# Two MLPs behind a mixing layer: clamp from PSUM in the first 16 chunks, low parts on GpSimd, mixing steps spread anew

## What was changed

In the first 16 chunks (`direct`) VectorE clamps h to [-1, 1] straight from PSUM, ScalarE squares 0.5c+0.5, and the maximum is written back into the same PSUM bank, from which the high and low parts are made; the bank is then free only after the low part. ScalarE's relu of these chunks goes. GpSimd makes all low parts of the weights instead of VectorE. The mixing and softmax steps have other slots, `mid` runs at slots 4, 4, 5 instead of 4, 5, 6 (one later on VectorE in SECOND runs), the blocks of the next input are moved before the store, and the tails of the last tile are turned and added on VectorE instead of being folded by a matmul. All runs still have 8 chunks.

```diff
-        MID_AT = (4, 5, 6)
+        MID_AT = (4, 4, 5)
...
+                self.direct, self.c0 = direct, 0
...
+            def act(self, q):
+                return hidden[q % 4] if self.direct else act_full[q % 2]
...
-                Half(FIRST, ahead, 0, n0, end=ended, attention=mixing(mixed, 2, (1, 2, 3))),
-                Half(SECOND, now, 0, n0 + HC, attention=mixing(mixed, 5, (0, 1, 2, 4, 5, 6))),
-                Half(FIRST, ahead, 1, n0 + 2 * HC, flip=mixed if mixes else None, flip_at=2,
-                     attention=mixing(mixed, 11, (0, 1))
-                     + (attend(soft, SOFTMAX, (3, 4, 6, 6, 7, 7), exp=5) if softens else [])),
-                Half(SECOND, now, 1, n0 + 3 * HC, mid=ahead, turn=mixed if mixes else None, turn_at=(2, 3),
-                     attention=mixing(soft, 0, (0, 1))),
+                Half(FIRST, ahead, 0, n0, end=ended, attention=mixing(mixed, 2, (1, 3))),
+                Half(SECOND, now, 0, n0 + HC, attention=mixing(mixed, 4, range(8))),
+                Half(FIRST, ahead, HC, n0 + 2 * HC, flip=mixed if mixes else None, flip_at=1,
+                     attention=mixing(mixed, 12, (0,))
+                     + (attend(soft, SOFTMAX[:4], (3, 4, 6, 7), exp=5) if softens else [])),
+                Half(SECOND, now, HC, n0 + 3 * HC, mid=ahead, turn=mixed if mixes else None, turn_at=(2, 3),
+                     attention=(attend(soft, SOFTMAX[4:], (0, 0)) if softens else []) + mixing(soft, 0, (1, 2))),
...
-            Half(FIRST, Tile(0, 0), 0, 0, sums=SECOND, new_weights=True,
-                 attention=attend(TILE1, SOFTMAX[2:], (0, 0, 0, 0)) + attend(TILE1, PRODUCTS, range(1, 8)),
-                 turn=TILE1, turn_products=tuple(zip((4, 5, 6, 7), PRODUCTS)),
+            Half(FIRST, Tile(0, 0), 0, 0, direct=True, sums=SECOND, new_weights=True,
+                 attention=attend(TILE1, SOFTMAX[2:], (1, 1, 2, 2)) + attend(TILE1, PRODUCTS[:5], range(3, 8)),
+                 turn=TILE1, turn_products=tuple(zip((5, 6, 7), PRODUCTS)),
                  splits=((0, 1, 2), (1, 1, 3), (3, 2, 0), (4, 2, 1), (5, 2, 2), (6, 2, 3), (7, 3, 0))),
-            Half(FIRST, Tile(0, 0), 1, HC, sums=SECOND, new_weights=True,
-                 turn=TILE1, turn_at=(3, 4), turn_products=tuple(zip((0, 1, 2), PRODUCTS[4:])),
-                 attention=attend(TILE2, SOFTMAX, (2, 3, 6, 6, 7, 7), exp=5),
+            Half(FIRST, Tile(0, 0), HC, HC, direct=True, sums=SECOND, new_weights=True,
+                 turn=TILE1, turn_at=(4, 5), turn_products=tuple(zip((0, 1, 2, 3), PRODUCTS[3:])),
+                 attention=attend(TILE1, PRODUCTS[5:], (0, 1)) + attend(TILE2, SOFTMAX, (2, 3, 6, 6, 7, 7), exp=5),
                  splits=((0, 3, 1), (1, 3, 2), (2, 3, 3), (4, 4, 0), (5, 4, 1), (6, 4, 2), (7, 4, 3))),
             Half(FIRST, TILE1, 0, 2 * HC, mid=Tile(0, 0), mid_sums=SECOND,
-                 attention=attend(TILE2, MIXING[0:2], (6, 7)),
-                 splits=((0, 5, 0), (1, 5, 1), (3, 5, 2), (7, 5, 3))),
+                 attention=attend(TILE2, MIXING[0:4], (1, 3, 6, 7)),
+                 splits=((0, 5, 0), (1, 5, 1), (2, 5, 2), (3, 5, 3), (6, 6, 0), (7, 6, 1))),
             Half(SECOND, Tile(0, 0), 0, 3 * HC, new_weights=True,
-                 attention=attend(TILE2, MIXING[2:10], range(8)),
-                 splits=tuple((q, 6 + q // PARTS, q % PARTS) for q in range(2 * PARTS))),
-            Half(FIRST, TILE1, 1, 4 * HC, flip=TILE2, flip_at=2,
-                 attention=attend(TILE2, MIXING[10:], (0, 1, 2)) + attend(TILE3, SOFTMAX, (3, 4, 6, 6, 7, 7), exp=5)),
-            Half(SECOND, Tile(0, 0), 1, 5 * HC, new_weights=True, mid=TILE1, turn=TILE2, turn_at=(2, 3),
-                 attention=attend(TILE3, MIXING[:2], (0, 1))),
+                 attention=attend(TILE2, MIXING[4:12], range(8)),
+                 splits=((0, 6, 2), (1, 6, 3), (2, 7, 0), (3, 7, 1), (4, 7, 2), (5, 7, 3))),
+            Half(FIRST, TILE1, HC, 4 * HC, flip=TILE2, flip_at=1,
+                 attention=attend(TILE2, MIXING[12:], (0,)) + attend(TILE3, SOFTMAX[:2], (3, 4), exp=5)),
+            Half(SECOND, Tile(0, 0), HC, 5 * HC, new_weights=True, mid=TILE1, turn=TILE2, turn_at=(3, 4),
+                 attention=attend(TILE3, SOFTMAX[2:], (0, 0, 0, 0)) + attend(TILE3, MIXING[:2], (1, 2))),
...
+                if s + 2 < TILES:
+                    move_blocks(s + 2, s % 2)
                 if s >= 1:
                     store(s - 1, (s - 1) % 2, (s - 1) // 2)
-                if s + 2 < TILES:
-                    move_blocks(s + 2, s % 2)
...
-            pool.wait_ge(identity_ready, 1)
...
+            pool.wait_ge(att_step, steps_before(1))
+            for at, (lo, raw, hi) in enumerate(((up_lo, raw_up, up_hi), (up_tail_lo, raw_up_tail, up_tail_hi))):
+                pool.wait_ge(weights_hi, at + 1)
+                nc.gpsimd.tensor_tensor(lo[0][:, 0:P], raw[0][:, 0:P], hi[0][:, 0:P].bitcast(FP32),
+                                        ALU.subtract).then_inc(first_lo, 1)
+            for piece in range(2 * PIECES):
+                m, c, i = piece // PIECES, piece % PIECES, piece % 2
+                skip = P if piece == 0 else 0
+                cols, chunks = slice(c * PF + skip, (c + 1) * PF), slice(c * PC, (c + 1) * PC)
+                for part, (lo, raw, hi) in enumerate((
+                    (up_lo[m][:, cols], raw_up[i][:, skip:PF], up_hi[m][:, cols]),
+                    (up_tail_lo[m][:, cols], raw_up_tail[i][:, skip:PF], up_tail_hi[m][:, cols]),
+                    (down_lo[m][:, chunks, :], raw_down[i][:, :, 0:P], down_hi[m][:, chunks, :]),
+                    (down_tail[m][:, chunks, TAIL:P], raw_down[i][:, :, P:D], down_tail[m][:, chunks, 0:TAIL]),
+                )):
+                    pool.wait_ge(weights_hi, piece * PARTS + part + 1)
+                    nc.gpsimd.tensor_tensor(lo, raw, hi.bitcast(FP32), ALU.subtract).then_inc(weights_lo, 1)
...
                 if n >= 4:
-                    pe.wait_ge(act_ready, n - 3)
-                bank, c = hidden[q % 4], ph.h * HC + q
+                    pe.wait_ge(act_lo_ready if (ph if q >= 4 else before).direct else act_ready, n - 3)
+                bank = hidden[q % 4]
...
-            def fold_tails():
...
+            def turn_tails():
                 pe.wait_ge(last_tail_ready, 1)
                 for j in range(J):
-                    bank, jj = hidden[j // (J // 2)], j % (J // 2)
-                    nc.tensor.matmul(bank[:, jj * D + P:(jj + 1) * D], tail_area[:, j * P:(j + 1) * P],
-                                     fold[:, :], start=True, stop=True)
+                    last = nc.tensor.transpose(hidden[2][:, j * P:(j + 1) * P], tail_area[:, j * P:(j + 1) * P],
+                                               identity[:, :])
+                last.then_inc(tails_turned, 1)
...
-                nc.scalar.activation(act_hi[q % 4][:, :], act_full[q % 2][:, :], ACT.Copy).then_inc(act_hi_ready, 1)
+                nc.scalar.activation(act_hi[q % 4][:, :], ph.act(q)[:, :], ACT.Copy).then_inc(act_hi_ready, 1)
...
-                    act.wait_ge(hidden_ready, n + 1)
-                    if n >= 2:
-                        act.wait_ge(act_ready, n - 1)
-                    if ph.kind == FIRST:
-                        nc.scalar.activation(c[:, :], h[:, :], ACT.Relu, bias=0.5, scale=0.5).then_inc(curve_ready, 1)
-                    else:
-                        nc.scalar.activation(c[:, :], h[:, :], ACT.Tanh).then_inc(curve_ready, 1)
+                    if not ph.direct:
+                        act.wait_ge(hidden_ready, n + 1)
+                        if n >= 2:
+                            act.wait_ge(act_ready, n - 1)
...
                         act.wait_ge(clamp_ready, ph.l0 + q + 1)
-                        nc.scalar.activation(c[:, :], c[:, :], ACT.Square).then_inc(square_ready, 1)
+                        scale, shift = (0.5, 0.5) if ph.direct else (1.0, 0.0)
+                        nc.scalar.activation(c[:, :], c[:, :], ACT.Square, bias=shift,
+                                             scale=scale).then_inc(square_ready, 1)
...
+                dve.wait_ge(tails_turned, 1)
+                turned = hidden[2][:, :].rearrange("p (j d) -> p j d", d=P)
+                nc.vector.tensor_copy(result[:, :, P:D], turned[:, :, TAIL:P]).then_inc(tails_copied, 1)
+                dve.wait_ge(tails_copied, 1)
+                nc.vector.tensor_tensor(result[:, :, P:D], turned[:, :, 0:TAIL], result[:, :, P:D],
+                                        ALU.add).then_inc(result_tails, 1)
                 dve.wait_ge(output_turned, 1)
-                nc.vector.tensor_copy(result[:, 0:n, :].rearrange("p j d -> p (j d)"),
-                                      hidden[0][:, 0:n * D]).then_inc(result_ready[0], 1)
...
-                nc.vector.tensor_tensor(act_lo[q % 4][:, :], act_full[q % 2][:, :], act_hi[q % 4][:, :].bitcast(FP32),
```

(136 more changed lines are left out.)

7 lines of the change are left out of this document (2 added, 5 removed).

## The program it belongs to

```
# mixing: 2 x 4096 tokens, 192 wide, 8 heads, 7 taps
w = softmax(weight_gen, axis=-1)
x = einsum('bshk,bskhg->bshg', w, windows_of_7(x_padded))    # -> 8192 x 192
# first MLP, w_in 192 x 2048, w_out 2048 x 192
h = x @ w_in
g = where(h >= 1, h, where(h <= -1, 0, (h + 1)**2 / 4))
x = g @ w_out
# second MLP, same shapes
h = x @ w_in
out = (h - tanh(h)) @ w_out
```

## Baseline

| what | value |
|---|---|
| time, 3 runs | 1206.55 us median (1206.05 to 1208.04) |
| profiled execution, its time / its span | 1206.13 us / 1204.3 us |
| busy PE / DVE / ACT / POOL | 1188.3 / 1042.4 / 791.8 / 3.0 us |
| granted TensorE clock, mean | 0.999 |
| PE busy in 0 to 15, 15 to 30, 30 to 50, 70 to 90 us | 12.86 of 15, 13.74 of 15, 18.86 of 20, 15.29 of 20 us |
| PE busy in 450 to 650, 650 to 850 us | 199.55 of 200, 199.56 of 200 us |
| last down matmul (L453) starts at | 1198.92 us |
| DVE L790 weight low part, 128x512, mean of the up_lo group | 628 ns |
| DVE L794 act_lo / L822 act_full / L802 cap | 687 / 687 / 419 ns |
| ACT L608 relu / L617 square / L598 act_hi | 581 / 622 / 632 ns |
| DVE mixing step, 128x768 | 950 to 956 ns |

### One profiled run, no edit

One profiled execution on the slowest core, in us unless ns is written; L12 is line 12 of the kernel. 1 busy time (PEld: TensorE's weight loads), 2 busy tenths in 40 slices (PEclk: granted clock), 3 DMA queues, 4 the chain that ended last, 5 costly groups with the idle time before them and its releaser, 6 DMA issues.

```text
span 1204.3 us, 15887 instructions
## 1 busy us (share of the span) xinstructions
PE 1188.3 (99%) x5266; PEld 978.9 (81%) x5266; DVE 1042.4 (87%) x1747; ACT 791.8 (66%) x1427; POOL 3.0 (0%) x9
## 2 busy tenths in 40 slices
PE   8989999999999999999999999999999999999998
PEld 7868888788888888888888888888888888888877
DVE  8999898897989989898898988979899898977765
ACT  5876666666666666667666666666666666667654
POOL 1000000000000000000000000000000000000000
PEclk9999999999999999999999999999999999999999
DMA  7320102011010101101011020110101010000001
GB/s 219 111 62 9 42 14 50 8 18 39 14 50 13 43 8 19 46 15 50 3 20 42 14 51 9 18 38 16 49 14 47 4 20 8 14 14 6 8 1 27
DMA packets 112422, 37.74 MB, mean 31 GB/s; under 512 B 101338, under 2 KB 107990, under 8 KB 112340
## 3 DMA queue, kind: packets, MB, share of 16 engines
q1 hardware_dynamic: 112196, 36.54, 12.7%
q10 hardware_dynamic: 144, 0.20, 0.0%
HBM read 24.89 MB, written 6.29 MB: 26 GB/s over the span
## 4 chain that ended last, share of the span: by engine, by line
DVE 59%; PE 20%; ACT 14%; issue 6%; DMA 0%; ACTq 0%; DVEq 0%
DVE act_lo L794 16%; DVE act_full L805 11%; PE hidden L426 10%; DVE act_full L822 9%; ACT act_hi L598 7%; DVE mixed L713 5%; DVE product L708 5%; DVE curve L802 4%; ACT curve L617 3%; PE sum_main L460 2%; PE sum_tail L461 2%; PE sum_tail L458 2%; PE sum_main L456 2%; PE sum_main L457 2%; ACT curve L610 1%
## 5 line engine op out<-in xcount | busy, mean ns | idle before, releaser
L598 ACT ACTIVATE act_hi<-act_full 128x512 fp32r<-128x512 f32 x512 | 323.2, 632 | 353.2 <-DVE act_full L805 246.1
L794 DVE TENSOR_TENSOR act_lo<-act_full,act_hi 128x512 fp32r<-128x512 f32 x512 | 349.6, 687 | 116.8 <-ACT act_hi L598 112.9
L426 PE MATMUL hidden<-in_hi,up_hi 128*128 128x512 f32 x512 | 201.0, 393 | 8.3 <-issue 4.7
L460 PE MATMUL sum_main<-act_lo,down_hi 128*128 128x512 f32 x511 | 200.7, 393 | 2.4 <-DVE act_lo L794 1.3
L426 PE MATMUL hidden<-in_tail,up_tail_hi 128*128 128x512 f32 x512 | 199.9, 390 | 0.2 <-DVE in_tail L733 0.2
L426 PE MATMUL hidden<-in_lo,up_hi 128*128 128x512 f32 x512 | 199.9, 390 | 0.0
L426 PE MATMUL hidden<-in_hi,up_lo 128*128 128x512 f32 x512 | 199.8, 390 | 0.0
L426 PE MATMUL hidden<-in_tail,up_tail_lo 128*128 128x512 f32 x512 | 199.6, 390 | 0.0
L456 PE MATMUL sum_main<-act_hi,down_hi 128*128 128x512 f32 x511 | 199.3, 390 | 0.0
L458 PE MATMUL sum_tail<-act_hi,down_tail 128*128 128x512 f32 x511 | 199.3, 390 | 0.0
L457 PE MATMUL sum_main<-act_hi,down_lo 128*128 128x512 f32 x511 | 199.3, 390 | 0.0
(11 more groups left out here) (97 smaller groups left out, 1049.8 us busy)
## 6 DMA issues: line engine op xcount, KB each, us to landing
x_win<-in_x SPq DMA_DIRECT2D x14, 960.0 KB
out<-raw_up SPq DMA_DIRECT2D x360, 16.0 KB, 1.5
in_lo<-result SPq DMA_DIRECT2D x224, 16.0 KB, 1.8
raw_down<-in_moe_w_out SPq DMA_DIRECT2D x8, 384.0 KB, 4.4
raw_up<-in_moe_w_in SPq DMA_DIRECT2D x8, 256.0 KB, 3.2
raw_up_tail<-in_moe_w_in SPq DMA_DIRECT2D x16, 128.0 KB, 4.0
logits<-in_weight_gen SPq DMA_DIRECT2D x16, 112.0 KB, 2.2
end_main<-result SPq DMA_DIRECT2D x112, 16.0 KB, 1.8
```

Source lines behind the costliest of these rows:

```text
L426: last = nc.tensor.matmul(bank[:, :], w[m][:, c * P:(c + 1) * P], v[m][b][:, :], start=k == 0, stop=k == 4)
L460: nc.tensor.matmul(main[:, :], down_hi[m][:, c, :], lo[:, :], start=False, stop=final)
L598: nc.scalar.activation(act_hi[q % 4][:, :], act_full[q % 2][:, :], ACT.Copy).then_inc(act_hi_ready, 1)
L794: nc.vector.tensor_tensor(act_lo[q % 4][:, :], act_full[q % 2][:, :], act_hi[q % 4][:, :].bitcast(FP32), ALU.subtract).then_inc(act_lo_rea ...
```

## Measured

The kernel now needs 1.0% less time.

The kernel after takes 1194.03 us (median, 1193.97 to 1194.05), the kernel before 1206.38 us beside it (1206.05 to 1208.04): a ratio of 0.9895 (95% interval 0.9878 to 0.9912), 12.35 us less. The forecast was 1198 us, with a range of 1194.5 to 1202.

The account below looks back on a forecast made before the run. TensorE was taken to bound the kernel at 2.27 us a chunk, 1162 us for 512. The terms 6.4 + 1.7 + 0.8 + 0.3 - 0.6 = 8.6 us gave 1198 us, range 1194.5 to 1202.

Parts of the forecast that it names:

- nearly all the time to be won lies in the first 90 us: Whole kernel: time TensorE stands still lies nearly all in the first 90 us, where VectorE is behind making weights' low parts.
- TensorE as the bound, at 2.27 us a chunk: Whole kernel: ten matmuls a chunk take 2.27 us once the pipe runs; 512 chunks are 1162 us.
- The 4.7 us stop before chunk 24: Before the second MLP's first chunk: TensorE idles 4.7 us for VectorE's low tail; input should be ready by about 72 us.
- the 1.7 us of the slow chunk behind it: Chunk 24, after the stop: 3.95 us instead of 2.27 at a lower clock; counted within the 6.4 us gain.
- The relief of VectorE: Before chunk 24: removing weight splits of about 0.63 us each from VectorE helps the input be ready by about 72 us.
- The clock term: Chunk 24, behind the stop: a lower clock makes it 1.7 us longer, 3.95 us instead of 2.27.
- 1.7 us won less 0.6 us charged for the bank held longer: First chunks: waits for weights and partly the first maximum go, 1.7 us; clamp and bank freed 1.3 us later cost 0.6.
- the wait for the maximum: At the start: part of the 0.9 us wait for the first maximum was to go, within the 1.7 us gain.
- The clamp from PSUM as a cost only: First chunks: clamp takes some 0.27 us more of VectorE than the cap; with the later-freed bank, 0.6 us charged.
- The later wait for a middle step, 0.8 us: After the start: the single later wait for the middle steps, 0.8 us, goes with their earlier slots.
- the end, 0.3 us: End of the kernel: the new end saves perhaps 0.3 us.
- The way to the slower side: In 14 tile periods: eight mixing steps in a row cost TensorE 1 us each, about 1212 us; chance of slower 0.07.

## Looking back

### Why the prediction was wrong

- **The main cause.** The kernel takes 12.35 us less (1194.03 against 1206.38). The profiled executions show where: 4.41 us are won before chunk 52 and 7.28 us from there to the last chunk. The larger part is a stop that came back in every tile period of 73 us: VectorE was late for the low part of the last chunk of a FIRST run, and TensorE lost 0.42 to 0.68 us each time, 6.0 us in thirteen periods. With nothing but the new slots of the mixing and softmax steps in these periods the kernel took 1200.09 us against 1207.03, and the stop was gone from chunk 91 on. The part at the start rests on less work for VectorE, since GpSimd makes the low parts of the weights: with them put back on VectorE the kernel took 1201.64 us, 7.6 us more.
- **The step that failed** was that nearly all the time to be won lies in the first 90 us, so that the repeating tile periods were put at nothing. PE's busy share there (199.55 of 200 us) hides the stops. The chunk starts show 2.69 us instead of 2.27 in eleven periods, from chunk 123 to 443, 4.9 us of gain between them, and 2.94 us in the two before. The new spread of the mixing steps, alone in the kernel before, gave 1200.09 us, and the turning steps ahead of the low part, alone, 1200.66 us, each against 1207.03. Either relief is enough, since VectorE was only some 0.4 us late. What looked like the direct cause, a mixing step ahead of that low part, was not: swapped alone it gave 1209.41 us, slower than before, because the stop moved to chunks in which VectorE needs 2.40 us.
- **The forecast was nearer than its reasoning.** For the start it counted 7.5 us (6.4 and 1.7 less 0.6), and the measured gain was 6.33 us at chunk 25 and 4.41 at chunk 52. What was counted too much there hid 3.1 of the 7.28 us left out, and that was luck.
- **TensorE as the bound, at 2.27 us a chunk:** right. In the kernel after no chunk from 53 to 494 takes longer than 2.3 us.
- **The 4.7 us stop before chunk 24 and the 1.7 us of the slow chunk behind it, 6.4 us in all:** right in kind, too large. The stop was VectorE's late low tail, though the profile calls it issue, but that tail still ends at 73.97 us, not 72, and the two brought 4.65 us (chunk 25 gained 6.33, chunk 23 only 1.68). The tail comes 4.73 us earlier: 2.27 because VectorE starts the first middle step earlier (70.25 us instead of 72.52), and 2.46 because the third follows it after 3.03 us instead of 5.49, as the first two share a slot. That distance stays short with the weights put back on VectorE (3.36 us) and with the relu kept (3.02), so it belongs to the slots. The relief of VectorE was the part sized too large. Two mixing steps of 0.94 and 0.95 us now stand ahead of the first middle step, at slots 1 and 3 instead of 6 and 7, and three caps beside GpSimd's subtractions take 0.91 to 1.14 us there instead of 0.42; neither was taken out by itself. The clock term held nearly to the tenth: after the shorter stop the chunk takes 2.35 us at a granted clock of 1.00, instead of 3.95 at 0.57.
- **The first chunks: 1.7 us won less 0.6 us charged for the bank held longer.** The net is 1.68 us at chunk 23 instead of 1.1. The waits for weights (1.5 us before) are gone. At chunk 4 TensorE waits 1.24 us for the low part of chunk 0, where before it waited 0.93 for that chunk's maximum: the charge was real, and the wait for the maximum was not won.
- **The clamp from PSUM as a cost only:** wrong. With relu and cap kept in the first 16 chunks, and GpSimd on the weights, the kernel took 1198.06 us, 4.0 us more.
- **A loss not forecast:** between chunks 25 and 52 the kernel after gives back 1.92 us (6.33 to 4.41). At chunk 48 it loses 1.1 us, where TensorE waits 0.85 us for the low tail of tile 2's input, and at chunk 35 0.5 us (2.79 us instead of 2.27). The change turns that input one slot later, and before it was ready 1.6 us ahead of the need, less than one slot of 2.27 us; this fits, but was not run by itself. Both losses stay with the weights back on VectorE and with the relu kept, so neither of these two parts causes them. What delays chunk 35 stays open.
- **The later wait for a middle step, 0.8 us, and the end, 0.3 us.** Chunk 495 takes 2.80 us instead of 3.24, so 0.4 us; in a kernel before with the middle steps one slot later this wait doubled (0.81 to 1.66 us). The end, from the last down matmul to the end of the span, is 4.96 us instead of 5.38, 0.4 us.
- **The way to the slower side**, eight mixing steps in a row making VectorE late by 1 us a period, did not come. VectorE's SECOND chunk with a mixing step takes 2.07 us (one starts at 239.62 us, the next at 241.69), below TensorE's 2.27, since that step stands where VectorE would wait for the high part.
- **What stays open.** The middle steps' earlier slots were not run by themselves, nor the new slots at the start. The parts can't be added up either. In both kernels with a part taken back, the weights or the clamp, TensorE stops for 3 us before tile 1's input, which the change turns one slot later; the kernel before had no such stop. So 7.6 and 4.0 us are what these parts are worth inside the change, and not gains over the kernel before. With the weights back on VectorE chunk 25 even starts 1.0 us later than before.

### What to carry to other kernels

Read an engine with overlapping records by the spacing of its starts, or by the count in equal stretches, not by its busy share; a stop of 0.4 us that repeats thirteen times is worth more than was won at the one large stop of the wait list (6.0 against 4.65 us). Where a helper engine works in a strict order, look for its idle time before a handed-back result and put other work into it: the same instructions in another order took 6.4 us off (1200.66 against 1207.03). Before blaming the instruction that stands ahead of a late one, look how late the engine already is there. And what a part costs when it is taken back is not what it won: look whether the rest of the change has used up the slack that was there before.

### What the runs showed of the hardware

A VectorE instruction can last up to 2.7 times as long beside a GpSimd subtraction. The timeline of the kernel after has a cap from SBUF to SBUF of 1.13 us, and a low part of 1.78 us, where the usual durations are 0.42 and 0.69:

```profile
58.95 1.29 POOL L433 TENSOR_TENSOR up_lo<-raw_up,up_hi 128x512 fp32r<-128x512 f32 x1 [1.85 <-ACT up_hi L570]
...
59.39 1.13 DVE L835 TENSOR_SCALAR curve<-curve 128x512 f32<-128x512 f32 x1 [0.24 <-ACT curve L634]
```

```profile
81.26 1.55 POOL L433 TENSOR_TENSOR down_lo<-raw_down,down_hi 128x512 fp32r<-128x512 f32 x1 [1.30 <-ACT down_hi L570]
81.58 1.78 DVE L813 TENSOR_TENSOR act_lo<-act_full,act_hi 128x512 fp32r<-128x512 f32 x1
```

The cap ends 0.28 us after the GpSimd instruction, so most of its 1.13 us runs beside it. The Trainium skill, SBUF — State Buffer, section "Who interferes with whom", says that GpSimd and VectorE share a port pair as an exclusive lock, which a VectorE instruction in a 2-port mode needs, as does one with two SBUF inputs while GpSimd reads SBUF. The trace agrees where GpSimd started first: all four caps took 0.91 to 1.14 us, and the two low parts from SBUF took 1.78 and 1.22. Eight other low parts from SBUF ran 0.2 to 0.6 us beside a GpSimd instruction but had started before it, and they kept their 0.68 us; there GpSimd's instruction was the longer one (1.36 to 1.71 us for 128x512 instead of 1.29). The 16 clamps and 16 low parts whose activations lie in PSUM stayed at 680 and 679 ns on average, though 12 and 11 of them ran beside GpSimd's work. With the weights on VectorE the caps in that stretch are back at 421 ns.

GpSimd took 1.29 us for a 128x512 subtraction, VectorE 0.69 us. Even so it kept up: in the kernel after no chunk's matmul waits for GpSimd. With the relu kept in the first 16 chunks one did, for 0.65 us.
